# Decayed k turned by VectorE and moved by DMAs instead of transposed by TensorE, in batches 1 to 3

**Profile.** How to read it: one execution, slowest core, us unless ns; L and a number is a source line. 1 busy time by engine, 2 the same in 40 slices (tenths; PEclk the granted TensorE clock), 3 DMA queues, 4 the chain that set the end, 5 groups by cost and what they waited for, 6 DMA issues and landing times.

```text
span 723.5 us, 12712 instructions
## 1 busy us (share of the span) xinstructions
PE 718.9 (99%) x4230; PEld 676.7 (94%) x4230; DVE 473.0 (65%) x1245; ACT 325.4 (45%) x899; POOL 200.3 (28%) x354
## 2 busy tenths in 40 slices
PE   9999999999999999999999999999999999999998
PEld 7999999999999999999999999998888888888898
DVE  7988888875988875888884412347474655647361
ACT  6876544433544442544443331337353543527160
POOL 4876564333343332334432440210000000000000
PEclk9999999999999999999999999999999999999999
DMA  9965535542435544343531323012120111120201
GB/s 204 234 149 92 85 58 113 77 70 68 54 45 84 103 81 72 56 57 57 112 63 25 97 88 121 34 44 77 23 61 19 30 54 34 45 44 1 44 0 44
DMA packets 240751, 50.99 MB, mean 70 GB/s; under 512 B 221936, under 2 KB 237872, under 8 KB 240688
## 3 DMA queue, kind: packets, MB, share of 16 engines
q1 hardware_dynamic: 236368, 44.86, 32.9%
q0 software_dynamic: 1280, 4.72, 1.8%
q10 hardware_dynamic: 3040, 0.61, 0.5%
HBM read 37.17 MB, written 12.98 MB: 69 GB/s over the span
## 4 chain that ended last, share of the span: by engine, by line
PE 98%; DVE 1%; issue 0%; ACT 0%; POOL 0%; DVEq 0%; POOLq 0%
PE bank L889 21%; PE bank L905 21%; PE bank L971 14%; PE bank L993 11%; PE bank L801 5%; PE bank L980 4%; PE bank L769 4%; PE bank L877 4%; PE bank L842 3%; PE bank L1015 2%; PE bank L806 2%; PE bank L799 2%; PE bank L764 1%; PE bank L726 1%; PE bank L858 1%; PE bank L1002 1%
## 5 line engine op out<-in xcount | busy, mean ns | idle before, releaser
L1135 ACT ACTIVATE hid_hi<-bank 128x384 fp32r<-128x384 f32 x96 | 47.2, 492 | 117.5 <-PE bank L889 117.4
L1424 DVE SCALAR_TENSOR_TENSOR hid_lo<-bank,hid_hi 128x384 fp32r<-128x384 f32 x96 | 53.3, 555 | 68.2 <-ACT hid_hi L1135 67.3
L889 PE MATMUL bank<-u_hi,wch_hi 128*128 128x384 f32 x288 | 72.0, 357 | 0.0
L889 PE MATMUL bank<-u_lo,wch_hi 128*128 128x384 f32 x288 | 65.9, 336 | 0.0
L905 PE MATMUL bank<-hid_lo,wch_hi 128*128 128x384 f32 x288 | 65.6, 335 | 0.0
L889 PE MATMUL bank<-u_hi,wch_lo 128*128 128x384 f32 x288 | 65.6, 335 | 0.0
L905 PE MATMUL bank<-hid_hi,wch_hi 128*128 128x384 f32 x288 | 65.4, 334 | 0.0
L905 PE MATMUL bank<-hid_hi,wch_lo 128*128 128x384 f32 x288 | 65.4, 334 | 0.0
L633 POOL TENSOR_SCALAR_AFFINE_SELECT relu_k<-relu_k 128x256 f32<-128x256 f32 x72 | 29.3, 407 | 111.3 <-ACT relu_k L1117 111.3
L1100 ACT ACTIVATE x_hi<-bank 128x96 fp32r<-128x96 f32 x96 | 23.5, 245 | 78.3 <-PE bank L806 65.4
L1334 DVE SCALAR_TENSOR_TENSOR qs_lo<-qkd,rhead,qs_hi 96x128 fp32r<-96x128 f32 x144 | 50.8, 392 | 10.3 <-ACT qs_hi L1129 8.9
(11 more groups left out here) (202 smaller groups left out, 1741.2 us busy)
## 6 DMA issues: line engine op xcount, KB each, us to landing
w_raw<-in_moe_w_ch SPq DMA_DIRECT2D x12, 384.0 KB, 3.5
vt<-in_v SPq DMA_DIRECT2D x48, 72.0 KB, 2.3
x_scratch<-x_sum SPq DMA_DIRECT2D x18, 192.0 KB, 2.1
x_sum<-x_scratch SPq DMA_DIRECT2D x72, 48.0 KB, 2.2
out<-x_half SPq DMA_DIRECT2D x40, 64.0 KB, 1.9
qka_words<-in_alpha SPq DMA_DIRECT2D x49, 48.0 KB, 2.2
qka_words<-in_k SPq DMA_DIRECT2D x49, 48.0 KB, 2.3
qka_words<-in_q SPq DMA_DIRECT2D x49, 48.0 KB, 2.3
```

The lines of the kernel that those rows point to most:

```text
L889: mm = nc.tensor.matmul(dst, ch1_w(a, n % KC, jj), u[c][:, n % KC, half * HT:(half + 1) * HT], start=(n == 0), stop=(n == 3 * KC - 1))
L1135: nc.scalar.activation(dst, b_ring[t % 2][:, 0:HT], func).then_inc(tile_hi, 1)
L1424: ins = nc.vector.scalar_tensor_tensor(dst, src, 0.0, hi, ALU.max, ALU.subtract)
```

**Starting point.**

- time, median of 3 runs: 725.25 us (725.24 to 725.31)
- span of the profiled execution: 723.5 us
- TensorE matmul busy: 718.9 us, 99%
- TensorE weight load busy: 676.7 us, 94%
- VectorE busy: 473.0 us, 65%
- ScalarE busy: 325.4 us, 45%
- GpSimd busy: 200.3 us, 28%
- SyncE's DMA queue, share of 16 engines: 32.9%
- chain that ended last, TensorE's share: 98%

**Computes.**

```python
for t in range(S):                                   # attention, q k v alpha: (4, 8, 768, 48)
    state = alpha[:, :, t, :, None] * state + np.einsum('bhd,bhe->bhde', k[:, :, t], v[:, :, t])
    y[:, :, t] = np.einsum('bhd,bhde->bhe', q[:, :, t], state)
...
h = np.maximum(xt @ w_tok1, 0.0) @ w_tok2            # mixer: over tokens (768 -> 256 -> 768)
u = x + h.transpose(0, 2, 1)
h2 = np.maximum(u @ w_ch1, 0.0) @ w_ch2              # over channels (384 -> 1536 -> 384)
x = u + h2
...
k = np.maximum(xk @ w_k, 0.0)                        # channel mix (384 -> 1024 -> 384)
return sigmoid(xr @ w_r) * (k * k @ w_v)
```

**Modification.** In batches 1 to 3 TensorE's `turn_k` and ScalarE's copy to `kdt` go. VectorE transposes the decayed k within blocks of 32x32 into a new buffer `kdb`, and SyncE places each block by a DMA of its own (SBUF to SBUF, 32 rows of 128 bytes), 12 for a step, 20 steps in a batch. SyncE's loads and stores are put into the same order of slots. `scores_done` now follows the scores themselves. `hid` has two buffers instead of three, and the channel mix takes one of its areas from `qs` instead of `hid`.

```diff
-    HJ = 3
+    HJ = 2
...
+        kdb = sb("kdb", [P, 2, P])
...
+        MOVES = 16 * (W2 // 32) * (P // 32)
...
+            def move_kd(r, i):
+
+                if step(r, i)[0] == NC - 1:
+                    return
+                sp.wait_ge(kd_turned, NST * (r - 1) + updates(r, i) + 1)
+                sp.wait_ge(y_done, STEPS * r + i - 1)
+                for g in range(0, W2, 32):
+                    for t in range(0, P, 32):
+                        sp.dma_start(kdt[t:t + 32, i % 2, g:g + 32], kdb[g:g + 32, i % 2, t:t + 32])\
+                          .then_inc(kdt_moved[i % 2], 16)
...
+            def batch_slot(r, s):
+                prep, yo = prepared(r, s), step_in(s, 2)
+                for k in range(2 * KC):
+                    if step_in(s - 1, 3) == unit_last(k):
+                        store_x(r, k)
+                    if step_in(s - 2, 3) == unit_last(k):
+                        load_x_blocks(r, k)
...
+                if prep is not None:
+                    nr, n = prep[0], prep[1] // TM + 1
+                    if prep[1] % TM == TM - 1 and n < HALVES - 1:
+                        load_half(nr, n + 1)
+                    if prep[1] % TM == TM - 1 and n >= HALVES - 1 and nr + 1 < B:
+                        load_half(nr + 1, n + 1 - HALVES)
+                    move_kd(*prep)
...
             for r in range(1, B):
-                if r > 1:
-                    for n in range(2, 5):
-                        load_half(r, n)
-                        load_half_v(r, n)
-                for unit in range(2 * KC):
...
+                for s in range(SLOTS):
+                    batch_slot(r, s)
...
-                if is_first(r) or c == NC - 1:
-                    mm.then_inc(scores_done, 1)
-
-            def turn_k(r, i):
-
-                if step(r, i)[0] < NC - 1:
-                    nc.tensor.transpose(scores_kdT(r, i)[1], qkd[0:W2, second_of(i), :], ident[0:W2, 0:W2])\
-                        .then_inc(scores_done, 1)
+                mm.then_inc(scores_done, 1)
...
-                    pe.wait_ge(kdt_ready, NST * r + updates(r, i) + 1)
+                    if is_first(r):
+                        pe.wait_ge(kdt_ready, updates(r, i) + 1)
+                    else:
+                        pe.wait_ge(kdt_moved[i % 2], kdt_moves(r, i))
...
-                if step(r, i)[0] < NC - 1:
-                    nc.scalar.activation(kdt[:, i % 2, 0:W2], scores_kdT(r, i)[1], ACT.Copy).then_inc(kdt_ready, 1)
...
+            def turn_kd(r, i):
+
+                if step(r, i)[0] == NC - 1:
+                    return
+                dve.wait_ge(qkd_ready, STEPS * r + i + 1)
+                if r > 1 or i >= 2:
+                    dve.wait_ge(kdt_moved[i % 2], kdt_moves(r, i) - MOVES)
+                nc.vector.transpose(kdb[0:W2, i % 2, :], qkd[0:W2, second_of(i), :]).then_inc(kd_turned, 1)
...
                 if prep is not None:
+                    turn_kd(*prep)
                     split_low(*prep)
```

More of the change, by code:

```diff
@@ L144, in attention_mixer_channel_mix @@
         x_flat = [x[n][:, :, :].rearrange("p a c -> p (a c)") for n in range(2)]
+        qs_flat = [qs[n][:, :, :].rearrange("p a c -> p (a c)") for n in range(2)]
         hid_flat = [hid[n][:, :, :].rearrange("p a c -> p (a c)") for n in range(2)]
         mix_out = [[[x_flat[n][:, c * UT:(c + 1) * UT] for c in range(KC)] for n in range(2)],
-                   [[x_flat[n][:, KC * UT:(KC + 1) * UT]] + [hid_flat[n][:, c * UT:(c + 1) * UT] for c in range(KC - 1)]
-                    for n in range(2)]]
+                   [[x_flat[n][:, KC * UT:(KC + 1) * UT], hid_flat[n][:, 0:UT], qs_flat[n]] for n in range(2)]]
         k2 = [wch2[n][:, 0:NF * UT].rearrange("p (j t) -> p j t", j=NF) for n in range(2)]
@@ L225, in attention_mixer_channel_mix @@
         kdt_ready = sem("kdt_ready")
+        kd_turned = sem("kd_turned")
+        kdt_moved = [sem(f"kdt_moved{n}") for n in range(2)]
         y_done = sem("y_done")
@@ L362, in updates, with kdt_moves @@
             return min(i, NST) if is_first(r) else (NC - 1) * (i // NC) + min(i % NC, NC - 1)
+        MOVES = 16 * (W2 // 32) * (P // 32)
+        def kdt_moves(r, i):
+            before = [j for j in range(i + 1) if j % 2 == i % 2 and step(1, j)[0] < NC - 1]
+            each = [j for j in range(STEPS) if j % 2 == i % 2 and step(1, j)[0] < NC - 1]
+            return MOVES * (len(each) * (r - 1) + len(before))
         def state_before(r, i):
@@ L487, in _ @@
                              allow_slow_non_contiguous=True).then_inc(mu_loaded, 16)
+            def batch_slot(r, s):
[5 more added lines that the diff above has]
+                        load_x_blocks(r, k)
+                if s == 0 and r > 1:
+                    store_x(r - 1, 2 * KC - 1)
+                if s == 1 and r > 1:
+                    load_x_blocks(r - 1, 2 * KC - 1)
+                if r == 1 and s in (4, 6, 8):
+                    load_piece(NMIX - 5 + s // 2)
+                if prep is not None:
[5 more added lines that the diff above has]
+                    move_kd(*prep)
+                if yo is not None and yo % TM == TM - 1:
+                    n = yo // TM + 2
+                    if n < HALVES:
+                        load_half_v(r, n)
+                    elif r + 1 < B:
+                        load_half_v(r + 1, n - HALVES)
@@ L488, in _ @@
             load_half(1, 1)
             load_half_v(1, 1)
-            for n in range(2, 5):
[L491 to L498, removed]
-            for r in range(1, B):
-                if r > 1:
-                    for n in range(2, 5):
-                        load_half(r, n)
-                        load_half_v(r, n)
-                for unit in range(2 * KC):
[L505 to L513, removed]
+            move_kd(1, 0)
@@ L515, in _ @@
+            for r in range(1, B):
+                for s in range(SLOTS):
+                    batch_slot(r, s)
+            store_x(B - 1, 2 * KC - 1)
+            load_x_blocks(B - 1, 2 * KC - 1)
             for n in range(NMIX, NALL):
@@ L755, in attention_scores @@
                     pe.wait_ge(am_copied, STEPS * (r - 1) + i)
-                if i >= banks:
-                    pe.wait_ge(kdt_ready, NST * r + updates(r, i + 1 - banks))
+                if is_first(r) and i >= banks:
+                    pe.wait_ge(kdt_ready, updates(r, i + 1 - banks))
                 scores, kdT = scores_kdT(r, i)
@@ L827, in attention_part @@
                     attention_out(r, yo)
-                if sc is not None:
-                    turn_k(r, sc)
             def claim(b, t):
@@ L1508, in _ @@
                 head_part(s)
+            turn_kd(1, 0)
             split_low(1, 0)
```

**Estimate beforehand.** SyncE's issues were to bound batches 1 to 3: 168 us a batch against TensorE's 119, so +49, +49 and +35, taken as +125 after some hiding. Predicted 850 us, 8 in 10 between 785 and 925.

**Outcome.** The edit cost 49.6% of the run time.

The kernel after takes 1084.98 us, the one before 725.25 us: 1.496 times as long (95% interval 1.494 to 1.498), 360 us more. The direction was forecast, the size was not: 850 us, with a range that ended at 925.

The account below looks back on a forecast made before the run.

Parts of the forecast that it names:

- 0.4 us for an issue: Moves on SyncE in batches 1 to 3: 240 issues a batch at 0.4 us each, 96 us a batch.
- The mechanism: Batches 1 to 3: SyncE's issues take 168 us a batch against TensorE's 119, so TensorE waits.
- the other issues: SyncE's loads per batch: eight halves and two of v at 7.1 us each, 57; six rounds of x, 15.
- the forecast's sum: SyncE's issues per batch against TensorE's 119 us: about +60 us at 0.3 us an issue, about +205 at 0.5.
- The discount for hiding: Batches 1 to 3: of +49, +49 and +35 us, some hides in slots without moves, so +125 is taken.
- The saving: TensorE in batches 1 to 3: 60 transpositions removed at 0.09 us each, 5.4 us in all.
- Two channel-up buffers: Channel mix: two buffers cost nothing, since channel-up j follows channel-down j-2 on TensorE anyway.
- VectorE's turn: VectorE gains a transposition, on an engine with 28 us or more of slack per batch.
- TensorE's clock fell, as was feared: TensorE: a granted clock that falls while it waits could add to the loss; no size given.

**Why the prediction was right in its direction and wrong in its size.**

**The main cause is the price of issuing DMAs on SyncE.** The change adds 720 DMAs to one engine that issues them one after the other. In the kernel after SyncE's issues fill 227.1 of the 234.8 us of batch 2, and a batch that took 119 us takes 235. With the moves left out the kernel took 722.37 us; with the same bytes in 240 issues 792.81; with 720 issues 1084.98; with 720 issues that read DRAM instead, at 0.421 us each and not 0.590, 965.41 in one run.

**What failed: the size of one term, 0.4 us for an issue.** The mechanism was right: SyncE's issues add up to more than TensorE's time for a batch, and TensorE waits. The price was set near the cheapest issues of the kernel before, stores of 0.33 and 0.37 us, and below the 0.5 us of its loads, on the ground that it is mostly fixed. That ground holds: in the kernel after the median issue of 32 rows is 0.590 us, and with 96 rows a DMA it is 0.595. But the price goes by the pair of memories too. With the same 32 rows read from DRAM into SBUF it is 0.421 us, close to the estimate, and from SBUF to SBUF 0.590; no DMA of the kernel before moved within SBUF, so no row of it had this price. The batch's sum of moves is 153.7 us (0.64 each, with the spaces between) where 96 was predicted; the other issues are 73.4 where 72 was predicted. The sum is 227, not 168, against TensorE's 119. Even at the 0.5 us of the loads the forecast's sum gave only 205 us more, and that was where its range ended; 360 were measured.

**The discount for hiding failed too.** By the forecast the issues exceed TensorE's time by 49, 49 and 35 us in the three batches, and 8 of these 133 us were taken off because some of the moves were to hide in slots without moves. Next to nothing was hidden: SyncE's rows of batch 2 leave 2.05 us in spaces of over 0.3 us, and the period, 235 us, is the sum of the issues plus the spaces between them. So of the 235 us that the forecast fell short by, about 172 are the moves' price (460 us of moves in three batches, where 288 were predicted), 22 the other issues (224 where 202 were predicted, most of it in batch 1), 28 the spaces between the groups of issues, which the sum left out, and 8 the discount; some 5 lie outside these sums. The third batch, with two halves fewer to load, has 219.1 us of issues and took 232.5 us all the same: 9.4 us of it are spaces of over 0.3 us, most of them behind its last move.

**The saving was real but mis-sized.** 0.09 us for each transposition on TensorE was read from where the next matmuls start. With TensorE's transposition and ScalarE's copy put back in place of turn and moves the kernel took 726.12 us, with the turn alone and neither moves nor transposition 722.37, so 3.75 us, 0.0625 each, instead of 5.4. It is lost in the 360.

**The other parts were judged right.** Two channel-up buffers were to cost nothing: with SyncE's new order and TensorE's transposition the kernel took 1.0012 times the one before (1.0002 to 1.0021). VectorE's turn was to fit in its slack: it takes 18.2 us in all, and with the moves left out TensorE waits 0.4 us for VectorE.

**TensorE's clock fell, as was feared, but does not set the end.** The granted clock was 1.00 in the batches before and 0.80 in batch 2 after, a mix of its two levels, 2.4 and 1.2 GHz, in an engine that waits 255.9 us for the moves. Its busy time grew by 94.3 us (718.9 to 813.2), and waits and growth make 350 of the span's 357.5 us more. These are the same loss seen from TensorE: SyncE, the engine that it waits for, has little idle time in which a slower matmul could have held it up: its spaces of over 0.3 us come to 2.5, 2.1 and 9.4 us in the three batches, 14 of the 360. This last point is argued from SyncE's rows, not tried alone.

The Trainium skill, in "DMA: Bandwidth & Descriptors", section "Issuing engines are not separate DMA queues", says that the time a sequencer takes to initiate a DMA "is usually small relative to the DMA itself". For one move the trace agrees only in part: 0.59 us of issue is a third of the 1.7 us to landing. For the twelve of a step it does not carry: issued 0.63 us apart, they overlap until they land, and their issues, 7.48 us, do not overlap.

**What to carry to other kernels.**

Count the DMAs that a change puts on one issuing engine, multiply by the price of one issue, add what that engine issues already, and compare with the stage's period: here 240 a batch at 0.6 us came to more than the whole period of 119 us, for 0.06 us of matmul time saved with each 12. Take the price from a DMA between the same two memories; where no row has one, give the range the spread of those that do and more. Bytes are the wrong measure for such moves: a third of the DMAs with the same bytes gave back 292 of 360 us.

**What the runs showed of the hardware.**

Within SBUF an issue from SyncE took 0.59 us at the median whether it had 32 or 96 rows of 128 bytes; from DRAM with 32 rows it took 0.42, and the loads of q, k, alpha, 384 short rows each, took 0.47. The time seems to lie partly with the DMA before: the first move after another kind of DMA takes 0.51 us, and the store that follows a move 0.58 where it takes 0.37 in the kernel before. Part of the chain of the kernel after (start, us, what), L461 being the store:

```profile
259.66 0.59 SPq L455
260.29 0.59 SPq L455
260.89 0.04 issue
260.93 0.58 SPq L461
261.51 0.05 issue
261.61 0.51 SPq L455
262.16 0.60 SPq L455
```

What takes this time was not tried. Nor was a second issuing engine for part of the moves, so the runs do not show whether the price is SyncE's own or that of something behind it that all issuing engines would share.
